# Linear attention and two MLPs: 96 unused bytes behind V in SBUF

## The diff under test

One more tensor of 24 floats per partition is allocated behind V. Nothing reads or writes it. V takes 5 * 8 * 65 * 4 = 10400 bytes of each partition, which is 81 * 128 + 32, and everything in front of V is a multiple of 128 bytes long; so what follows V starts 32 bytes past a multiple of 128 before the change and at one after it. This holds for tg, gh, gl, stage, ident, ones, kmax, x2b, kvf, kvh, kvl, arows and acols. acols is 96 bytes long, so kmt and kx, which come behind it, start at a multiple of 128 before and 96 bytes past one after. The layout of the second MLP has its own allocations and does not move.

```diff
             A = sb("A", [P, MAIN + RCOL])
             V = sb("V", [P, TT + 1, H, D + 1])
+            sb("pad_v", [P, 24])
             tg = sb("tg", [P, 2, TOK])
             gh = sb("gh", [P, 2, TOK], F32R)
             gl = sb("gl", [P, 2, TOK], F32R)
```

## The computation

```python
q_s = softmax(q, axis=-1); k_s = softmax(k, axis=2)
kv = np.einsum('bhsd,bhse->bhde', k_s, v)
x = np.einsum('bhsd,bhde->bhse', q_s, kv)      # -> (4608, 512)
h = x @ w_in
g = np.maximum(h, 0.0) + alpha * np.minimum(h, 0.0)
x = g @ w_out
h = x @ w_in2
e = np.exp(h - h_max); sm = e / (np.sum(e, -1) + 1e-09)
solu = h * sm
ln = (solu - mu) / np.sqrt(var + 1e-06) * g_ln
return ln @ w_out2
```

## Where the time went without the edit

| | |
|---|---|
| median of 3 runs | 1295.68 us |
| the profiled execution, its own time | 1295.62 us |
| its span in the trace | 1293.8 us |
| granted TensorE clock, mean | 0.997 |
| PE busy | 1281.2 us, 99% |
| DVE busy | 692.7 us, 54% |
| ACT busy | 387.2 us, 30% |
| POOL busy | 345.6 us, 27% |

### One profiled run, no edit

One profiled execution on the slowest core, in us unless ns is written; L12 is line 12 of the kernel. 1 busy time (PEld: TensorE's weight loads), 2 busy tenths in 40 slices (PEclk: granted clock), 3 DMA queues, 4 the chain that ended last, 5 costly groups with the idle time before them and its releaser, 6 DMA issues.

```text
span 1293.8 us, 16928 instructions
## 1 busy us (share of the span) xinstructions
PE 1281.2 (99%) x6277; PEld 1046.4 (81%) x6277; DVE 692.7 (54%) x965; ACT 387.2 (30%) x625; POOL 345.6 (27%) x289
## 2 busy tenths in 40 slices
PE   7999999999999999999999999999999999999998
PEld 6788888888888888888888888888888888888887
DVE  7865744644644644644644323345765555555552
ACT  4333212212222222212212212123544444444432
POOL 5333233233233234134134222223211111111110
PEclk8999999999999999999999999999999999999999
DMA  8543211311311311311310100301554444444432
GB/s 204 139 119 84 83 37 53 90 36 41 101 36 41 102 36 41 102 36 41 102 36 4 66 1 9 122 33 41 186 171 142 143 146 146 146 146 146 146 122 74
DMA packets 136018, 114.82 MB, mean 89 GB/s; under 512 B 56857, under 2 KB 117809, under 8 KB 135089
## 3 DMA queue, kind: packets, MB, share of 16 engines
q1 hardware_dynamic: 135936, 114.37, 30.0%
q10 hardware_dynamic: 48, 0.01, 0.0%
HBM read 76.03 MB, written 38.32 MB: 88 GB/s over the span
## 4 chain that ended last, share of the span: by engine, by line
PE 98%; DVE 1%; DMA 0%; issue 0%; ACT 0%; POOL 0%; DVEq 0%
PE ps_y L1219 10%; PE ps_y L1218 10%; PE ps_h L1201 10%; PE ps_y L1217 10%; PE ps_h L1202 10%; PE ps_h L1203 10%; PE ps_y L1337 5%; PE ps_y L1339 5%; PE ps_y L1338 5%; PE ps_m L1267 3%; PE ps_h L1267 3%; PE ps_m L1268 3%; PE ps_h L1268 3%; PE ps_h L1272 3%; PE ps_m L1272 3%; PE ps_m L1127 2%
## 5 line engine op out<-in xcount | busy, mean ns | idle before, releaser
L527 POOL TENSOR_TENSOR gl<-tg,gh 128x512 fp32r<-128x512 f32 x144 | 192.0, 1333 | 600.2 <-ACT gh L646 600.2
L646 ACT ACTIVATE gh<-tg 128x512 fp32r<-128x512 f32 x144 | 91.1, 633 | 610.5 <-PE ps_y L1219 444.6
L944 DVE TENSOR_SCALAR tg<-ps_h,acols 128x512 f32<-128x512 f32 x144 | 107.7, 748 | 249.9 <-PE ps_h L1203 248.2
L1219 PE MATMUL ps_y<-gh,WO 128*128 128x512 f32 x576 | 228.7, 397 | 0.0
L1217 PE MATMUL ps_y<-gh,WO 128*128 128x512 f32 x576 | 228.3, 396 | 0.0
L1218 PE MATMUL ps_y<-gl,WO 128*128 128x512 f32 x576 | 228.2, 396 | 0.0
L1201 PE MATMUL ps_h<-xh,W 128*128 128x512 f32 x576 | 227.7, 395 | 0.1
L1202 PE MATMUL ps_h<-xl,W 128*128 128x512 f32 x576 | 225.0, 391 | 0.0
L1203 PE MATMUL ps_h<-xh,W 128*128 128x512 f32 x576 | 224.7, 390 | 0.0
L1218 PEld LDWEIGHTS ps_y<-gl,WO 128*128 128x128 f32 x576 | 108.7, 189 | 25.0
L1219 PEld LDWEIGHTS ps_y<-gh,WO 128*128 128x128 f32 x576 | 108.2, 188 | 25.3
(11 more groups left out here) (163 smaller groups left out, 1639.8 us busy)
## 6 DMA issues: line engine op xcount, KB each, us to landing
z_scratch<-zb SPq DMA_DIRECT2D x35, 512.0 KB, 2.6
zt<-z_scratch SPq DMA_DIRECT2D x140, 128.0 KB, 3.0
y_scratch<-stage SPq DMA_DIRECT2D x36, 256.0 KB, 3.1
A<-k_dram SPq DMA_DIRECT2D x16, 512.0 KB, 5.0
V<-v_dram SPq DMA_DIRECT2D x32, 256.0 KB, 4.7
out_dram<-ost SPq DMA_DIRECT2D x32, 256.0 KB, 2.3
A<-q_dram SPq DMA_DIRECT2D x14, 512.0 KB, 5.1
stage<-kx_scratch SPq DMA_DIRECT2D x6, 1024.0 KB, 4.7
```

The source lines that it names most:

```text
L527: nc.gpsimd.tensor_tensor(gl[:, f % 2, :], tg[:, f % 2, :], gh[:, f % 2, :].bitcast(F32), ALU.subtract).then_inc(gl_ok, 1)
L944: nc.vector.tensor_scalar(tg[:, f % 2, :], ps_h[:, f % 2, :], 0.0, slope[:, f:f + 1], ALU.min, ALU.mult).then_inc(t_ok, 1)
L1219: mm = nc.tensor.matmul(o, WO[:, f, 1, cols], gh[:, f % 2, :], start=False, stop=(f == NF - 1))
```

## Timing with the edit

The kernel now needs 0.98% less time.

The kernel took 1283.18 us, median of 4 runs (1282.76 to 1283.55), against 1295.68 us before: ratio 0.9902, 95% interval 0.9885 to 0.992. That is 12.5 us less; 1284 was forecast. The profiled execution took 1283.55 us, its span is 1281.7 us.

The account below looks back on a forecast made before the run. The prediction took the kernel to be bound by TensorE at a full granted clock; 1295.7 - 11.5 - 0.4 = 1283.8 us, so 1284 us, 1281 to 1296 in 8 cases of 10.

Parts of the forecast that it names:

- bound by TensorE: Whole kernel: chain of waits 98% PE, PE 100% busy in every stretch looked at; slack on DVE, ACT and POOL.
- 144 down groups at 0.08 us: Main loop, groups of twelve matmuls with moving operand gh and gl: aligning them gives back 0.08 us each, 11.5 us.
- 0.4 for the x products: 84 matmuls with kvh or kvl as weights: 396 ns where 390 would do, about 0.5 us, 0.4 in the sum.
- the aligned yardstick: Main loop, twelve matmuls reading aligned xh and xl: 2.73 us against 2.81 for gh and gl, about 6.7 ns per matmul.
- the evenness of the down group: Twelve matmuls reading gh and gl: both halves equally slow while DVE, ACT, POOL work in turn, favouring address over contention.
- a multiple of 128 bytes is what is needed: Moving operands: xh and xl at multiples of 128 counted as aligned, gh and gl 32 bytes past as 6.7 ns slower.
- The other side named: ACT and POOL writing gh and gl during PE's reads cost the 7 ns: 1295.6 us, perhaps 1299; within 0.2% 0.16, slower 0.04.
- kmt and kx, which became misaligned: Buffers touched by DVE and DMA alone, off the path; no cost was put in the sum for them.

Follow-up runs that it names:

- the control: Against the kernel after, every down matmul (moving operand gh or gl) leaves out the last 32 of its 512 columns, reading 0 to 479; 1265.59 us.

## Looking back

### Why the prediction was right, and where it was not

The main cause: TensorE reads gh and gl as the moving operand of 1728 matmuls on a path that is 98% PE, and it took longer for them when they started off a 256-byte grid (a start that is no multiple of 256 bytes, counted from the first tensor). Before, they started 160 bytes past a multiple of 256; the 96 bytes put them on one. The twelve matmuls of a down group then took 2720 in place of 2806 ns, and the kernel 1283.18 in place of 1295.68 us. With gh and gl moved off again by 32 bytes, and the buffers behind them by 128, the kernel took 1297.9 us, beside 1296.65 for the kernel before in the same batch. With the buffers left where they are and only TensorE's reads of gh and gl started 32 bytes later (480 of the 512 columns) it took 1271.11 in place of 1265.59 us.

- That the kernel is bound by TensorE, so that each nanosecond between matmuls counts, was right: PE's busy time fell by 11.8 us, the time by 12.5.
- The size, 144 down groups at 0.08 us, 11.5 us, and 0.4 for the x products, was right within a tenth but for a reason that was incomplete. The up group was used as the aligned yardstick, and it was itself 14 ns slow, 2734 against 2720, behind each misaligned down group; in the timeline the two groups were 2.73 and 2.81 us. The true difference is 86 ns in the down group and 7 to 14 in the up group.
- That it is the address and not the traffic of ACT, DVE and POOL was argued from the evenness of the down group, and held up. With tg alone at its old offset, which three engines access, the kernel took 1283.4 us. With only the weights of the first MLP moved off the grid, which nobody writes in the loop, it took 1303.87 us. The evenness by itself did not show it: the run in which only the reads moved and the one in which only the weights moved do.
- That a multiple of 128 bytes is what is needed was taken over from the description of the change, and was wrong. With 224 bytes of padding in place of 96, everything still on multiples of 128, the kernel took 1294.13 us. The 96 bytes work because they happen to reach a multiple of 256. The forecast came out all the same, since both the old and the new address are judged alike by either rule; that is luck.
- The 0.4 to 0.5 us for the x products (the product of the softmaxed queries with kvh and kvl, which are its stationary operand) was of the right kind: with the weights of the first MLP off the grid 3456 matmuls lost 20.7 us, 6 ns each. The prediction counted 84 x products; the trace has 96, with 12 in the first chunk. For those it counted the records show 394 to 396 ns before and 392 to 393 after, about 0.2 us, and a run with kvh and kvl moved off gave 1283.87 beside 1283.4 us, which the scatter does not separate. So this term is not confirmed on its own.
- The other side named, contention and 1295.6 to 1299 us, did not come about. kmt and kx, which became misaligned, cost nothing that shows: the DVE total is 692.6 against 692.7 us.

The Trainium skill, "SBUF — State Buffer", section "Operand start alignment", says that an operand may start at any multiple of its element size, and that this is about legality and not speed, as its runs timed nothing. The runs here agree with the first and add the second: every layout ran, from 1283.2 to 1310.2 us. The Trainium skill, "TensorE: Matmul & The Clock Gate", section "Step-by-step: what each phase is for", says that weights and moving operand come through two independent read ports, so that loading the next weights takes no bandwidth from the running matmul. No run here shows the ports. What the runs show is that the weight side is not free of its address: misaligned weights alone stretched the spacing from 226.7 to 233.3 ns.

What stays open is the mechanism below the address. Both operands off cost no more than one (2800 ns per group with weights and moving operands off, as with weights alone). At full width the aligned up group behind a misaligned down group is slow too (2734 to 2759 ns in the stretch of 795 to 880 us, where no attention is woven in). In kernels whose down matmuls read only 480 columns that was not so: with all twelve reads moved to 32 bytes off the grid the down group took 2641 in place of 2601 ns and the up group 2719, as in the control. With six of the twelve moved, to 32 and 64 bytes, the down group took 2603 ns and the up group 2730. The grid is 256 bytes as far as starts at 0, 32, 128 and 160 bytes past a multiple show; others were not tried at full width. 512 is not needed: the kernel after has gh, by its offset, at an odd multiple of 256 and xh at a multiple of 512, and both run at 226.7 ns. The offsets count from the first tensor, and its own address was not read. stage, ident and ones, which the 96 bytes also moved, were not moved off the grid by themselves.

### What to carry to other kernels

When TensorE is the bound, add up the bytes in front of every matmul operand, moving and stationary, and try each at a multiple of 256 bytes per partition (shown here for fp32r matmuls of 128x512); a single odd-sized tensor (here V with 65 floats per head) shifts all that follow it. In the profile, compare the distance of starts between lines with the same shape: 2.81 against 2.73 us per twelve was the whole finding. The group that serves as the yardstick can be slowed as well, as the up group was here. In an experiment that shifts a buffer, keep every other buffer where it was, or the run measures two things: pads of 128 bytes in all moved the buffers behind them off the grid in several runs here.

### What the runs showed of the hardware that was not expected

- The grid is 256 bytes and not 128: 1294.13 us with gh, gl and what follows at 128 past a multiple of 256, 1283.18 at a multiple.
- A stationary operand off the grid costs as much as a moving one, 233.3 against 226.7 ns per matmul of 128x512 in fp32r, though the weight loads overlap the matmuls and are listed at 188 ns in either case; and the two do not add up.
- At 32 and at 128 bytes past the grid (weights at 32, moving operands at 128, xh at 32) groups took the same 2800 ns in the plain stretch of 795 to 880 us. With gh and gl off the grid, and the up group's operands and all weights on it, the down group took 2781 to 2806 ns.
- The cost is no fixed sum per matmul: with gh at 32 and gl at 128 the down group took 2781 ns, and an aligned up group behind it 2759 instead of 2720. With 480 columns, six of twelve reads off the grid made the group 2 ns longer, all twelve 40 ns.
- DVE and ACT were indifferent: DVE's two operations on tg took 748 and 691 ns in either layout, ACT's copy to gh 633 and 632. POOL's subtraction took 1333 ns before and 1346 after, though its operands are on the grid after; with tg alone off it took 1347, so the offset of tg did not matter.
